# Scores of the first two attention steps side by side, both maxima ahead of the gate weights, and a new order of work in the first half

## What was changed

Masking: in odd halves the first two attention steps are now masked by TensorE, which adds a mask with two bf16 products for each step, as the first half does already; VectorE's `copy_predicated` for them goes. The other steps stay with VectorE.

Order in halves 1 to 7: the scores of steps 0 and 1 are computed next to each other, ahead of both hidden groups 0 and 1; VectorE makes the maxima of both steps before the second part of the gate weights; ScalarE makes the exponentials of both before the first two ReLUs. The second hidden group goes to bank 6 in place of 7, and the sigmoid's second and third products no longer use bank 3.

First half: 28 products in place of 36 to warm TensorE up; VectorE's first scans no longer wait for the constants; the loads, the key transposes, the diagonals, the scans and the products of GpSimd have a new order; one reciprocal (`inverse(5, 0)`) goes behind two steps of the attention; `transposes(0, 4)` and `(0, 5)` go ahead of `x_chunk(4)` and `(5)`.

```diff
-WARM_UP = 36
+WARM_UP = 28
 def mix_bank(hh, i):
     if i < FT and hh != LAST:
-        return 7
+        return 6 if i == 1 else 7
 def r_bank(h, t):
-    return (4, 5, 6 if h == LAST else 3)[t]
+    return (4, 5, 6)[t]
 def fill_a(i):
-    groups = {0: ((0,), ()), 1: ((1,), ()), 2: ((), (2,)), ...
+    groups = {0: ((), ()), 1: ((0, 1), ()), 2: ((), (2,)), ...
+        def masked_by_pe(h, i):
+            return h == 0 or (h % 2 == 1 and i < QM)
...
             load_w(0)
             sp.dma_start(u_sb[:, :], u).then_inc(L_U, 16)
             load_rk(0)
+            load_r_k(0)
             load_w(1)
-            load_r_k(0)
...
-            load_rk(2)
             load_v(1)
             sp.dma_start(wqk_sb[:, :, :], wqk).then_inc(L_QK, 16)
             sp.dma_start(wvg_sb[:, :, :], wvg).then_inc(L_VG, 16)
+            load_rk(2)
... GpSimd
-            products(2)
             carried(0)
             carry_product(2)
             decayed(2)
+            products(2)
             carried(1)
... ScalarE
                     exponentials(h, i)
-                    relu(h - 1, i)
+                    if i == 1:
+                        relu(h - 1, 0)
                     if i >= 1:
+                        relu(h - 1, i)
                         transposed(h, i - 1)
                         square(h - 1, i - 1)
... VectorE
                 if 1 <= i <= STEPS:
                     scale(h, i - 1)
-                if i < STEPS:
+                if i == 0:
+                    maxima(h, 0)
+                    maxima(h, 1)
+                elif 2 <= i < STEPS:
                     maxima(h, i)
...
-            dve.wait_ge(const_ready, 1)
             scan(0)
...
+            dve.wait_ge(const_ready, 1)
             masks(0)
...
             state_update(3)
             maxima(0, 2)
-            inverse(5, 0)
             scale(0, 2)
             maxima(0, 3)
+            inverse(5, 0)
+            scale(0, 3)
             masks(4)
-            scale(0, 3)
... TensorE
-                if i == 1 and h > 0:
-                    pe.wait_ge(r_ready, h * HC)
...
-                for e in range(2 if h == 0 else 0):
+                for e in range(2 if masked_by_pe(h, i) else 0):
                     mm(scores(h, i, e)[:, q0:w], ident_b[:, :], later_b[:, :], start=False).then_inc(score_psum, 1)
... output(h, 0) for h > 0
+                else:
+                    pe.wait_ge(relu_ready, (h - 1) * FT + 2)
... mix_gate: the third product
-                        pe.wait_ge(proj_dve, h * (QM + HC) + 1)
+                        pe.wait_ge(proj_dve, h * (QM + HC) + QM + 1)
...
             keep_warm(WARM_UP)
+            keys_by_token(0)
             linear_scores(0)
-            keys_by_token(0)
             update(0)
...
             output(0, 3)
+            transposes(0, 4)
             x_chunk(4)
-            transposes(0, 4)
             output(0, 4)
+            transposes(0, 5)
             x_chunk(5)
-            transposes(0, 5)
             output(0, 5)
```

More of the change, by code:

```diff
@@ L86, in mix_bank @@
     if i < FT and hh != LAST:
-        return 7
+        return 6 if i == 1 else 7
     return RING[i % 3] if hh == LAST else RING[i - FT]
 def r_bank(h, t):
-    return (4, 5, 6 if h == LAST else 3)[t]
+    return (4, 5, 6)[t]
 def fill_a(i):
-    groups = {0: ((0,), ()), 1: ((1,), ()), 2: ((), (2,)), 3: ((), (3,)), 4: ((), (4,)), 5: ((), (5,)), 6: ((6,), (7,))}[i]
+    groups = {0: ((), ()), 1: ((0, 1), ()), 2: ((), (2,)), 3: ((), (3,)), 4: ((), (4,)), 5: ((), (5,)), 6: ((6,), (7,))}[i]
     return tuple([q for g in place for q in range(KT * g, KT * (g + 1))] for place in groups)
@@ L221, in scores, with masked_until @@
             return bank[:, 2 * e:2 * e + 2, :].rearrange("p a x -> p (a x)")
+        def masked_by_pe(h, i):
+            return h == 0 or (h % 2 == 1 and i < QM)
+        def masked_until(h, i):
+            return sum(not masked_by_pe(a, x) for a in range(h + 1) for x in range(STEPS if a < h else i + 1))
         def diagonal_blocks(h, i):
@@ L409, in _ @@
             carried(4)
[L410 to L413, removed]
+            decayed(NC)
+            products(NC)
+            carry_product(NC + 1)
+            decayed(NC + 1)
+            products(NC + 1)
+            products(NC + 2)
+            carry_product(NC + 2)
+            decayed(NC + 2)
             for h in range(1, NHF - 1):
@@ L577, in _ @@
             keys_by_token(1)
-            diagonal(2)
             first_projections(0)
             x_chunk(1)
+            diagonal(2)
             first_projections(1)
@@ L606, in _ @@
             first_output(3)
+            transposed(0, 4)
             x_chunk(4)
-            transposed(0, 4)
             first_output(4)
@@ L697, in maxima @@
                 w = width(h, i)
-                if h > 0:
+                if not masked_by_pe(h, i):
                     dve.wait_ge(score_psum, h * TILES + 2 * i + 2)
@@ L701, in maxima @@
                                       bc(masked_out[:, :].unsqueeze(1), [P, 2, P])).then_inc(score_masked, 1)
-                    dve.wait_ge(score_masked, (h - 1) * STEPS + i + 1)
+                    dve.wait_ge(score_masked, masked_until(h, i))
                 for e in range(2):
                     n = 2 * i + e
-                    if h == 0:
-                        dve.wait_ge(score_psum, n + 1)
+                    if masked_by_pe(h, i):
+                        dve.wait_ge(score_psum, h * TILES + n + 1)
                     d.tensor_reduce(nmax[:, n:n + 1], scores(h, i, e)[:, 0:w], axis=AX.X, op=ALU.max, negate=True).then_inc(max_ready, 1)
@@ L856, in _ @@
             masks(1)
-            bonuses(2)
             state_update(1)
@@ L860, in _ @@
             inverse(3, 0)
+            bonuses(2)
+            scan(4)
             masks(2)
-            scan(4)
             inverse(3, 1)
@@ L891, in _ @@
             scale(0, 5)
-            whole_decay(NC)
-            whole_decay(NC + 1)
+            scan(NC)
+            inverse(NC, 0)
+            inverse(NC, 1)
+            scan(NC + 1)
+            inverse(NC + 1, 0)
+            inverse(NC + 1, 1)
             dve.wait_ge(pt_psum, parts_until(1, 0))
@@ L920, in _ @@
                 keys(h + 1, 0)
+                if h == 0:
+                    bonuses(NC)
+                    bonuses(NC + 1)
                 if has(h + 2):
@@ L966, in mix @@
                         pe.wait_ge(out_ready, (hh - 1) * HC + i + 1)
+                    elif hidden and i == 1:
+                        pe.wait_ge(r_ready, (hh + 1) * HC)
                     elif hidden and i > 0:
-                        pe.wait_ge(relu_ready, hh * FT + i)
+                        pe.wait_ge(relu_ready, hh * FT + (i if i > 2 else 1))
                     elif hidden and hh > 0:
@@ L1012, in score_step @@
                         x = mm(scores(h, i, e)[:, lo:hi], qk_sb[rows, m, q0:w], qk_sb[rows, QM + m, lo:hi],
-                               stop=h > 0 or hi != w)
-                        if h > 0 and hi == w:
+                               stop=not masked_by_pe(h, i) or hi != w)
+                        if not masked_by_pe(h, i) and hi == w:
                             x.then_inc(score_psum, 1)
-                for e in range(2 if h == 0 else 0):
+                for e in range(2 if masked_by_pe(h, i) else 0):
                     mm(scores(h, i, e)[:, q0:w], ident_b[:, :], later_b[:, :], start=False).then_inc(score_psum, 1)
@@ L1222, in _ @@
             x_chunk(0)
+            keys_by_token(1)
             linear_scores(1)
-            keys_by_token(1)
             update(1)
@@ L1230, in _ @@
             x_chunk(2)
+            keys_by_token(2)
             first_projections(2)
-            keys_by_token(2)
             score_step(0, 0)
```

## What the kernel has to compute

```python
# 1, linear attention: state is [B, H, 48, 48]
for t in range(S):
    cur = einsum('bhd,bhe->bhde', u[None] * kt, vt)
    y[:, :, t] = einsum('bhd,bhde->bhe', rt, state + cur)
    state = wt[:, :, :, None] * state + einsum('bhd,bhe->bhde', kt, vt)
# 2, mixture: top 2 of 4 gates, softmax over the four, masked where not chosen
for e in range(4):
    scores = (x @ wq[e]) @ (x @ wk[e]).T / 8;  causal: -1e9 above the diagonal
    a = softmax(scores)
    out += gate[e] * (a @ (x @ wv[e]) @ wo[e])
# 3, feed forward: xk, xr blend each token with the one before it
k = maximum(xk @ w_k, 0)
out = sigmoid(xr @ w_r) * (k * k @ w_v)
```

## Where the time went without the edit

| | |
|---|---|
| time, median of 3 runs | 694.41 us (693.5 to 694.41) |
| time of the profiled execution | 694.48 us |
| its span | 692.7 us |
| TensorE matmul busy | 675.4 us, 98% |
| TensorE weight load busy | 444.0 us, 64% |
| VectorE busy | 401.7 us, 58% |
| ScalarE busy | 322.1 us, 46% |
| GpSimd busy | 152.6 us, 22% |
| granted TensorE clock over the span | 1.00 |
| chain of waits, share by engine | PE 87%, DVE 7%, ACT 3%, issue 2%, POOL 1% |

### Its profile

One profiled execution on the slowest core, in us unless ns is written; L12 is line 12 of the kernel. 1 busy time (PEld: TensorE's weight loads), 2 busy tenths in 40 slices (PEclk: granted clock), 3 DMA queues, 4 the chain that ended last, 5 costly groups with the idle time before them and its releaser, 6 DMA issues.

```text
span 692.7 us, 12293 instructions
## 1 busy us (share of the span) xinstructions
PE 675.4 (98%) x4784; PEld 444.0 (64%) x4784; DVE 401.7 (58%) x795; ACT 322.1 (46%) x805; POOL 152.6 (22%) x200
## 2 busy tenths in 40 slices
PE   7998999999999999999999999999999999999998
PEld 7876656676656665676656665676665666566554
DVE  6999986392865567546574828747377223661200
ACT  2456656423661266722655136662276314563340
POOL 7663610061202520017010522005320000000000
PEclk9999999999999999999999999999999999999999
DMA  9998400005300180000700053000000000000000
GB/s 225 298 352 231 154 0 1 1 12 144 115 1 1 44 225 2 1 1 25 245 2 0 2 143 126 1 1 2 35 0 2 1 25 12 0 1 12 23 1 34
DMA packets 36921, 43.35 MB, mean 63 GB/s; under 512 B 2560, under 2 KB 27264, under 8 KB 36608
## 3 DMA queue, kind: packets, MB, share of 16 engines
q1 hardware_dynamic: 36864, 42.57, 21.0%
HBM read 37.84 MB, written 4.72 MB: 61 GB/s over the span
## 4 chain that ended last, share of the span: by engine, by line
PE 87%; DVE 7%; ACT 3%; issue 2%; POOL 1%; DVEq 0%; POOLq 0%; ACTq 0%
PE bank L951 76%; PE bank L955 6%; PE bank L1117 3%; PE bank L1113 2%; DVE nmax L707 2%; ACT shared L459 1%; DVE shared L720 1%; DVE idec L673 1%; DVE bank L700 1%; ACT L540 1%; DVE att L740 0%; ACT shared L468 0%; DVE rinv L717 0%; POOL rk_sb L355 0%; DVE rinv L715 0%
## 5 line engine op out<-in xcount | busy, mean ns | idle before, releaser
L951 PE MATMUL bank<-wv_sb,k_sb 128*128 128x384 f32 x384 | 139.4, 497 | 0.0
L951 PE MATMUL bank<-xk_sb,wk_sb 128*128 128x384 f32 x384 | 138.6, 500 | 0.6 <-ACT act_sb L443 0.6
L951 PEld LDWEIGHTS bank<-xk_sb,wk_sb 128*128 128x128 f32 x384 | 68.4, 189 | 50.2 <-issue 8.5
L951 PEld LDWEIGHTS bank<-wv_sb,k_sb 128*128 128x128 f32 x384 | 67.5, 190 | 38.8 <-issue 3.7
L459 ACT ACTIVATE shared<-bank,nmax 128x128 f32<-128x128 f32 (+5 forms) x96 | 59.9, 629 | 56.4 <-DVE nmax L707 56.3
L673 DVE RECIPROCAL idec<-dec 112x260 f32<-112x260 f32 x48 | 82.8, 1754 | 0.6
L386 POOL TENSOR_TENSOR state<-state,carry 112x512 f32<-112x512 f32 x20 | 22.0, 1099 | 252.4 <-DVE state L759 133.3
L951 PE MATMUL bank<-xT_sb,wqk_sb 128*128 128x384 f32 (+1 forms) x240 | 64.1, 424 | 0.6 <-ACT xT_sb L515 0.6
L497 ACT ACTIVATE att<-ident,bonus 128x128 f32<-128x128 f32 x192 | 58.1, 392 | 10.9 <-DVE bonus L681 10.9
L694 DVE TENSOR_TENSOR out_sb<-bank,sg_sb 128x384 f32<-128x384 f32 x24 | 13.3, 556 | 85.2 <-PE bank L951 85.0
L515 ACT COPY xT_sb<-bank 128x384 f32<-128x384 f32 x24 | 11.5, 480 | 98.3 <-PE bank L1117 98.3
(11 more groups left out here) (93 smaller groups left out, 927.7 us busy)
## 6 DMA issues: line engine op xcount, KB each, us to landing
rk_sb<-in_rk SPq DMA_DIRECT2D x24, 384.0 KB, 6.9
v_sb<-in_v SPq DMA_DIRECT2D x24, 256.0 KB, 7.4
w_sb<-in_wT SPq DMA_DIRECT2D x24, 227.5 KB, 5.0
r_sb<-in_rT SPq DMA_DIRECT2D x24, 224.0 KB, 5.5
k_sb<-in_kT SPq DMA_DIRECT2D x24, 224.0 KB, 6.1
out<-out_sb SPq DMA_DIRECT2D x24, 192.0 KB, 1.9
wk_sb<-in_w_k SPq DMA_DIRECT2D x1, 1536.0 KB, 10.8
wv_sb<-in_w_v SPq DMA_DIRECT2D x1, 1536.0 KB, 15.2
```

Source lines behind the costliest of these rows:

```text
L951: return nc.tensor.matmul(out, lhsT, rhs, start=start, stop=stop)
```

## On the chip

New time over old: 0.9929, so faster.

The changed kernel takes 688.84 us (median of 4 runs, 688.19 to 689.35), the kernel before took 693.95 us beside it (4 runs, 692.93 to 694.41). The ratio is 0.9929, with a 95% interval from 0.9916 to 0.9941: 5.1 us faster, and 1.0 us over the forecast of 687.8 us. The profiled execution took 688.83 us, with a span of 687.1 us.

What follows compares the result with a forecast made beforehand. TensorE, matmul busy 98%, was taken to set the time nearly everywhere. From 694.4 us, 5 for the first half and 1.5 for halves 1 to 7 gave about 688 us; predicted 687.8 us, range 684.5 to 691.5.

Steps and rivals of the forecast that it cites:

- The first half gives 4 to 6 us.: First half: earlier start, half of a reciprocal's wait and filled eviction waits together save 4 to 6 us.
- The earlier start: Warm-up: 28 products start real work about 2 us earlier, keys transposed first hide 0.7 us; 2.7 us, most should last.
- The moved reciprocal: First half: moving a 1.78 us reciprocal back saves half the 1.39 us wait for scaled probabilities.
- Transposes ahead of the last chunks: First half, near 66 us and the next such place: the moved chunk fills eviction waits, 1.2 us.
- The steps: Halves 1 to 7: early maxima remove 2.8 us of odd-half waits, 16 mask products cost 1.2 to 2.2; net about 1.5 us.
- even halves hold little: Even halves among halves 1 to 7: little to win there, no size given.
- The chance of 0.91: Whole kernel: chance of 0.91 that it is faster by over 0.2%.
- The bad case: Half 1's bonus sums and late reciprocal each stall TensorE 2 us, start gains are swallowed, masks cost 2.2 us: 696 us.

Runs made afterwards that it cites:

- the two kernels that were run ten times each: The kernel before with only the new first half, 694.16 us; the changed kernel with the old order of steps 0 and 1, 691.32 us.

## Looking back

### Why the time came out as predicted, and why the reasons did not

The forecast was 687.8 us, the time 688.84 us, but that was luck: the first half was forecast at about 5 us and gave nothing, the steps at 1.5 us and gave 5.1, and the two errors made up for each other. The main cause of the gain is the new order and masking of attention steps 0 and 1 in halves 1 to 7: that part of the diff alone took 688.60 us against 693.72, all of the 5.1 us. The new order of the first half alone took 694.16 us.

- *"The first half gives 4 to 6 us."* This step failed: it gave nothing. Its parts were not nothing: the transposes moved ahead gave 1.7 us, and the other moves gave it back.
- *The earlier start, 2.7 us, most of which should last.* It was mis-sized, and then lost. TensorE's first work came 2.35 us earlier in the profiles, but the profiled execution of the kernel before had a slow warm-up (its 36 products took 11.2 us and ended at 15.15 us; in four other kernels they ended at 13.7 to 14.2 us). Eight products fewer are worth 1.15 us at the start, and with 36 of them put back the changed kernel took 689.31 us, 0.5 us more. The new order around them takes it back: from the first work to the second scores it took 32.6 to 34.4 us in eight profiles, the old order 31.7 to 32.2 us in three. These scores stood 3.86 or 3.87 us behind the start of VectorE's gate weights in four kernels, and the gates behind a reciprocal, a bonus sum and two products of GpSimd. I had seen that VectorE was full and had not asked what fed it.
- *The moved reciprocal, half of a 1.39 us wait.* The sign was wrong. It took that wait away and made three of 0.72, 0.69 and 0.91 us, because VectorE's masks for the linear attention came 1.8 us later, counted from the second scores; and behind them the granted clock was 0.50 from 62 to 64 us. With VectorE's old order put back the kernel took 686.42 us, 2.4 us less. With two small products in the first of the three waits, and all else as it was, the clock stayed at 1.00 and the kernel took 687.36 us, 1.5 us less (0.9 us by the trace behind the waits): a good part of the loss is the clock.
- *Transposes ahead of the last chunks, 1.2 us.* Right. Alone on top of the new steps they took the kernel from 688.60 to 686.87 us, 1.7 us by time, 1.2 us by the trace.
- *The steps: waits of 2.8 us in the odd halves, "even halves hold little", masks at 1.2 to 2.2 us, net 1.5 us.* The waits went as told, but the sum was 5.35 us. In the odd halves the gain was 2.8 us with the masks paid. Their net price was put too high: the two pairs of an odd half cost 0.22 and 0.12 us from start to start, 1.4 us for all eight, but the side by side order without them would be 0.25 us shorter than the old one, so that with both changes an odd half has only 0.08 us more of TensorE's work up to its first transposes, 0.3 us in all. And the masks are not only a price. They take two operations of 0.43 us out of VectorE's chain ahead of the first scaling or, in the old order, ahead of the exponentials that the scores of step 2 wait for. With them on VectorE again TensorE waited 4.1 us in the four odd halves, these were 2.8 us longer, and the kernel took 690.27 us. The old order of scores and maxima with the masks on TensorE had the same odd halves (67.32 us against 67.45 in half 3), so that there the order does nothing and the masks do it, on the new banks; the masks without the new banks were not run.
- In the even halves the gain was 0.85 us each, 2.5 us in all, where the waits in the kernel before are 0.36 us each (0.20 for a bank, 0.16 for an eviction). The remainder is mostly TensorE's own: scores next to each other and hidden groups next to each other spare two changes between products over 64 rows and over 128 rows, and that saves 0.40 us by start times where neither kernel waits. In the odd halves the masks, products over 128 rows, stand behind each group of scores, so that the new order spares no change, and there it saves 0.05 us. The Trainium skill, TensorEngine Tiling (Array Packing), section Key Properties, says that changing the tiling mode drains the engine; by that rule each change costs, and the trace agrees (0.40 us for two changes fewer, 0.05 us for none). The early maxima are needed beside it: without them the even halves were 1.2 us longer than with them, and the kernel took 693.47 us, no better than before.

The chance of 0.91 for a faster kernel was sound. The bad case, in which VectorE's moved bonus sums and the late reciprocal each stall TensorE for 2 us, did not come to pass in half 1, whose length fell by 1.05 us. Its 696 us does not follow from the terms named with it either: 694.4 with two stalls of 2 us and 2.2 us of masks is 700.6, and only with the 2.8 us of waits and the 1.2 us of the moved transposes still won is it about 696.6.

What the clock is worth in a typical execution can be told from the record. Over the whole span it was 0.995 to 0.998 in all four executions of the changed kernel and 1.000 in all four with VectorE's old tail order, and the two kernels that were run ten times each were 1.3 and 1.5 us slower at 0.995 than at 1.000. So between 1 and 1.5 of the 2.4 us is the clock, an estimate from those two. The new first half alone lost its clock in eight of its ten executions too.

What stays open: which of the moves between the warm-up and the gates costs the head start; why one execution keeps its clock and the next of the same code does not; and why opening the way for the first scores gave no time. With the diagonal of chunk 3 moved the wait of 1.27 us fell to 0.53 and one of 1.78 us came behind it, the clock fell to 0.50 behind that in the profile, and the kernel took 686.96 us against 686.42, but its executions that kept the clock were no faster than 686.42 us either.

### What to carry to other kernels

When an engine is busy 98% of the span, its waits are not all that can be won: the order of its own products has a price, and here products over the same number of rows were cheaper side by side. An earlier start is worth only what the chain behind it lets through, so follow that chain before you count it, and take the start from more than one execution. When a long operation is moved off one consumer's path, ask whose path it lands on, and part a diff with many moves into its parts: here the best kernel, 686.42 us, is the change without one of its moves. Compare the granted clock of the executions too, not only their times: a new cluster of short waits can cost time by the clock as well as by the waiting, here about 1.4 us.

### What the runs showed of the hardware

- Behind three waits of 0.72, 0.69 and 0.91 us, between 57 and 61.3 us, the granted clock fell from 1.00 to 0.50 (2.4 to 1.2 GHz) and stayed there for 3 to 4 us; a group of score products 384 wide that takes 0.92 us then took 1.21, six transposes 1.53 in place of 0.87. In five other profiles with the same code there it fell earlier, later or for longer, up to about 7 us, and in one of them not at all. Two 128x128 products, 0.71 us in all, put into the first of these waits kept it at 1.00 in the profile and in three of four executions. A fall for which the mean over the span is 0.995 cost 1.3 to 1.5 us.
- In the three kernels with a moved diagonal it fell behind a wait of 1.66 to 1.78 us that ended near 45 us, with one of 0.53 us 4 to 5 us before it; in the changed kernel it stayed at 1.00 there, behind waits of 1.76 and 0.81 us.
- The warm-up's length is not fixed by its count: 36 products took from 9.8 to 11.2 us in different executions, while the clock in the windows stood at 1.00 throughout. A single profile of the start is a sample.
- Two changes fewer between fp32 products over 64 rows and over 128 rows saved 0.40 us with scores 128 wide, and 0.25 us with scores 512 wide.
- A pair of bf16 mask products, 0.28 us by its rows, costs 0.12 to 0.22 us from start to start; VectorE's `copy_predicated` for the same two tiles took 0.42 us.
